# The logits' shares of two pairs of units at once, and two buffers of raw weights in place of three

### Which function is being tuned?

```python
def reference(q, k, v, w_gate, w1, w2, phi, s_w1, s_w2):
    # attention: 4 x 8 heads, 1152 keys, 64 wide; queries averaged in pairs -> 576
    x = attention(q, k, v)                      # tokens: 2304 x 512
    # first mixture: all tokens by all 8 experts, weighted by P (8 rounds of normalizing)
    P = normalized(exp(x @ w_gate))             # 2304 x 8
    out = sum(P[:, e:e+1] * (relu(x @ w1[e]) @ w2[e]) for e in range(8))   # w1[e] 512 x 1024
    # second mixture: 32 slots, 4 per expert
    logits = out @ phi                          # 2304 x 32
    d = softmax(logits, over tokens)
    slots = d.T @ out
    slot_out = relu(slots[e] @ s_w1[e]) @ s_w2[e]   # for each expert's 4 slots
    return softmax(logits, over slots) @ slot_out
```

### What does the change do?

In the first eight blocks (`JOINED`) the shares of the pairs 1 and 2, 3 and 4, 5 and 6 are computed together, behind tiles 16, 24 and 32, in place of tiles 12 and 16, 20 and 24, 28 and 32. Pair 0 stays behind tile 8 and pair 7 behind tile 33. The last block keeps its order. The two tiles that TensorE turns at the end of a joined block are both turned behind the shares at tile 32. The moved units have five places in place of four in these blocks; the fifth place takes the 4 KB of each partition that the third raw buffer of w1 had, so there are two raw buffers. The third piece of w1 is now split by ScalarE at the end of its first loop, and two rows of the tail that lay in the third raw buffer lie in the fifth place.

```diff
-    RAWS = 3
+    RAWS = 2
-    MOVED_AT = [4, 5, 2, 3]
+    MOVED_AT = [4, 5, 2, 3, 6]
+    PLACES_JOINED = len(MOVED_AT)
+    PLACES_LAST = 4
-    PARTS_AT = [4 * r + 8 for r in range(PAIRS_H - 1)] + [BLOCKS[0] * UNITS + 1]
+    BLOCK_TILES = UNITS * TMAX
+    PARTS_AT = [4 * r + 8 for r in range(PAIRS_H - 1)] + [BLOCK_TILES + 1]
+    JOINED_AT = [8 * ((r + 1) // 2) + 8 for r in range(PAIRS_H - 1)] + [BLOCK_TILES + 1]
+    JOINED = range(0, NB - 1)
...
+    def parts_at(b):
+        return JOINED_AT if b in JOINED else PARTS_AT
+    def moved_index(v):
+        return v % PLACES_JOINED if v // UNITS in JOINED else v % PLACES_LAST
+    def moved_before(v):
+        was = [x for x in range(v) if moved_index(x) == moved_index(v)]
+        return was[-1] if was else None
...
-        g_rows = [wring[:, 20, :], wring[:, 21, :], w1_raw[:, 4, :], w1_raw[:, 5, :]]
+        g_rows = [wring[:, 20, :], wring[:, 21, :], *(h_t[:, 6, 2 * i:2 * i + 2, :].rearrange("p j n -> p (j n)") for i in range(2))]
...
-            + [("raw", w1_raw[:, 0:4, :], W1_PIECES - 1)] \
+            + [("raw", w1_raw[:, 0:4, :], W1_PIECES)] \
...
 (TensorE, for each tile n, behind hidden(n))
-                if n >= 1 and by_turning(tile_unit(n - 1)):
-                    turn(n - 1)
-                if at in PARTS_AT:
-                    parts(b, PARTS_AT.index(at))
-                if b >= 1 and at + UNITS * BLOCKS[b] in PARTS_AT:
-                    parts(b - 1, PARTS_AT.index(at + UNITS * BLOCKS[b]))
+                if n >= 1 and by_turning(tile_unit(n - 1)) and (b not in JOINED if at else b - 1 not in JOINED):
+                    turn(n - 1)
+                for pair in range(PAIRS_H):
+                    if parts_at(b)[pair] == at:
+                        parts(b, pair)
+                    if b >= 1 and parts_at(b - 1)[pair] == at + BLOCK_TILES:
+                        parts(b - 1, pair)
+                if at == 0 and b - 1 in JOINED:
+                    turn(n - 2)
+                    turn(n - 1)
...
 (ScalarE, VectorE and GpSimd, in move(v))
-                if v >= len(MOVED_AT):
-                    act.wait_ge(z_made, pairs_made(v - len(MOVED_AT)))
+                was = moved_before(v)
+                if was is not None:
+                    act.wait_ge(z_made, pairs_made(was))
...
 (ScalarE, before the tiles)
-                if i in (18, 22, 34):
-                    split_w1((18, 22, 34).index(i))
+                if i in (18, 22):
+                    split_w1((18, 22).index(i))
...
             keep_phi(QUADS - 1)
+            split_w1(PIECES)
...
 (VectorE, for each tile n)
-                late = b >= 1 and at == 5
-                if n >= 1 and not late:
+                joined = at == 0 and b - 1 in JOINED
+                late = b >= 1 and at == 5 or joined
+                kept_back = b in JOINED and at == BLOCK_TILES - 1
+                if n >= 1 and not late and not kept_back:
                     put_down(n - 1)
...
+                if joined:
+                    put_down(n - 2)
                 if late:
                     put_down(n - 1)
```

More of the change, by code:

```diff
@@ L897, in moved_place @@
         def moved_place(v):
-            return h_t[:, MOVED_AT[v % len(MOVED_AT)], :, :]
+            return h_t[:, MOVED_AT[moved_index(v)], :, :]
         def block_in(v, a, c):
@@ L1700, in keep_turned @@
                 if i == 0:
-                    dve.wait_ge(z_made, pairs_made(v - len(MOVED_AT)))
+                    dve.wait_ge(z_made, pairs_made(moved_before(v)))
                 dve.tensor_copy(moved_place(v)[:, :, i * P:(i + 1) * P].rearrange("p a (j i) -> p j a i", j=FB),
@@ L1720, in move @@
                 dve.wait_ge(staged_made, tiles_staged(BLOCKS[0] * v + 1))
-                if v >= len(MOVED_AT):
-                    dve.wait_ge(z_made, pairs_made(v - len(MOVED_AT)))
+                was = moved_before(v)
+                if was is not None:
+                    dve.wait_ge(z_made, pairs_made(was))
                 for a, c in BY_DVE:
@@ L1870, in move @@
                 pool.wait_ge(staged_made, tiles_staged(BLOCKS[0] * v + 1))
-                if v >= len(MOVED_AT):
-                    pool.wait_ge(z_made, pairs_made(v - len(MOVED_AT)))
+                was = moved_before(v)
+                if was is not None:
+                    pool.wait_ge(z_made, pairs_made(was))
                 for a, c in blocks:
```

### What does the profiler show before the change?

One profiled execution on the slowest core, in us unless ns is written; L12 is line 12 of the kernel. 1 busy time (PEld: TensorE's weight loads), 2 busy tenths in 40 slices (PEclk: granted clock), 3 DMA queues, 4 the chain that ended last, 5 costly groups with the idle time before them and its releaser, 6 DMA issues.

```text
span 1603.7 us, 32346 instructions
## 1 busy us (share of the span) xinstructions
PE 1570.3 (98%) x12139; PEld 1173.8 (73%) x12139; DVE 1229.4 (77%) x1825; ACT 990.7 (62%) x1672; POOL 1033.4 (64%) x1392
## 2 busy tenths in 40 slices
PE   9999999999999999999999999999999999999966
PEld 7888888888876777777777777777777777777434
DVE  6988888888865688887888878878888888787201
ACT  3544554445547787777777777777777777777001
POOL 3799999999940377666666666666756666666000
PEclk9999999999999999999999999999999999999989
DMA  9944252342108454444444444444444544565998
GB/s 229 279 84 74 53 104 54 75 83 54 31 2 299 136 180 163 160 158 153 166 159 156 163 162 157 158 158 161 162 153 163 167 151 158 190 230 204 426 429 356
DMA packets 208203, 264.57 MB, mean 165 GB/s; under 512 B 112736, under 2 KB 115936, under 8 KB 203744
## 3 DMA queue, kind: packets, MB, share of 16 engines
q1 hardware_dynamic: 208048, 262.51, 51.3%
HBM read 256.84 MB, written 10.88 MB: 167 GB/s over the span
## 4 chain that ended last, share of the span: by engine, by line
PE 65%; DMA 3%; DVE 0%; ACT 0%; issue 0%; SPq 0%
PE ring L1322 50%; PE ring L1345 4%; PE ring L1380 4%; DMA wring<-in_moe_w_dram 3%; PE ring L1230 1%; PE ring L1241 1%; PE ring L1442 1%; PE ring L1328 1%; PE ring L1520 0%; PE ring L1465 0%; PE ring L1356 0%; ACT hring L1554 0%; PE ring L1492 0%; PE ring L1372 0%; PE ring L1358 0%; PE ring L1497 0%
## 5 line engine op out<-in xcount | busy, mean ns | idle before, releaser
L1874 POOL COPY h_t<-h_t 32x256 f32<-32x256 f32 x1072 | 602.2, 562 | 363.7 <-DVE h_t L1715 321.2
L1322 PE MATMUL ring<-w_hi,x_split 128*128 128x512 f32 x2304 | 739.8, 395 | 0.0
L1322 PEld LDWEIGHTS ring<-w_hi,x_split 128*128 128x128 f32 x2304 | 432.4, 188 | 129.7 <-issue 24.3
L1322 PE MATMUL ring<-w_lo,x_split 128*128 128x512 f32 x1152 | 450.0, 391 | 0.0
L1660 DVE TENSOR_TENSOR w_lo<-w_raw,w_hi 128x1024 fp32r<-128x1024 f32 x288 | 352.9, 1226 | 95.8 <-ACT w_hi L1547 95.6
L710 POOL TENSOR_TENSOR acc<-acc,pt 128x576 f32<-128x576 f32 x210 | 316.5, 1507 | 30.1 <-POOL acc L710 1.4
L1547 ACT ACTIVATE w_hi<-w_raw 128x1024 fp32r<-128x1024 f32 x288 | 301.9, 1051 | 0.2
L615 DVE TENSOR_REDUCE neg_part<-ring 116x2 f32<-116x768 f32 (+1 forms) x240 | 227.3, 954 | 41.2 <-PE ring L366 26.6
L1593 ACT ACTIVATE wring<-ring,pw 128x512 f32<-128x512 f32 x224 | 153.2, 687 | 153.8 <-PE ring L1322 152.6
L1322 PEld LDWEIGHTS ring<-w_lo,x_split 128*128 128x128 f32 x1152 | 216.4, 188 | 41.8
L508 ACT ACTIVATE pt<-ring 128x576 f32<-128x576 f32 x288 | 181.5, 655 | 96.2 <-PE ring L383 93.1
(11 more groups left out here) (220 smaller groups left out, 1698.0 us busy)
## 6 DMA issues: line engine op xcount, KB each, us to landing
w_raw<-in_moe_w_dram SPq DMA_DIRECT2D x288, 512.0 KB, 3.3
wring<-in_moe_w_dram SPq DMA_DIRECT2D x18, 1024.0 KB, 7.7
wring<-in_moe_w_dram SPq DMA_DIRECT2D x6, 2048.0 KB, 18.3
xraw<-in_moe_w_dram SPq DMA_DIRECT2D x6, 2048.0 KB, 20.7
q_raw<-in_q_dram SPq DMA_DIRECT2D x56, 216.0 KB, 4.7
k_raw<-in_k_dram SPq DMA_DIRECT2D x56, 144.0 KB, 4.6
v_raw<-in_v_dram SPq DMA_DIRECT2D x56, 144.0 KB, 2.9
hring<-in_moe_w_dram SPq DMA_DIRECT2D x3, 2048.0 KB, 21.4
```

Of the source, the lines that this page charges most:

```text
L1322: last = pe.matmul(h_ps[n % BANKS][:, :], a[:, k, toks], w[:, k, :], start=(k == 0 and m == 0), stop=(k == DK - 1 and m == 2))
L1874: last = pool.tensor_copy(block_out(v, a, c), block_in(v, a, c))
```

### How fast was the old version?

| what | before |
|---|---|
| time, median of 3 | 1607.5 us |
| the profiled execution: time, span | 1605.52 us, 1603.7 us |
| TensorE matmuls busy | 1570.3 us (98%) |
| VectorE busy | 1229.4 us (77%) |
| GpSimd busy | 1033.4 us (64%) |
| ScalarE busy | 990.7 us (62%) |
| mean granted clock of TensorE | 0.993 |
| from 600 to 720 us: TensorE, VectorE, ScalarE, GpSimd busy | 120.0, 101.1, 90.2, 81.8 us |
| from 600 to 720 us: DMA share, rate | 0.49, 162 GB/s |
| idle before the matmuls' weight loads in the shares (`parts`), 600 to 1470 us | 20.7 us, 63 times |

### What was expected?

The prediction took TensorE to bound the kernel, 1570.3 of 1603.7 us busy. From 1607.5 us it took off about 10 for joined shares and grouped turned tiles and added 3.5 for loads: 1601 us, range 1595 to 1610.

### Did it help?

The kernel now needs 1.0% more time.

The changed kernel takes 1623.6 us (median of 4 runs, 1621.4 to 1627.4) where the kernel before takes 1607.5 us: 1.0101 of the time before, with a 95% interval of 1.0089 to 1.0114. It is 16.1 us slower. The execution that was profiled has a time of 1627.4 us and a span of 1625.6 us, 21.9 us above the 1603.7 us of before's profile.

A forecast was written before the change was run, and what follows sets the result against it.

The forecast's parts named there:

- The saving of one join: Shares at block tiles: a pair alone costs 1.20 us, a second beside it 0.86; joining saves 0.34, 24 times 8.2 us.
- the term for the loads: Loads and splits of w1 through two raw buffers: 5.6 us against 5.5, about 3 us lost, 0.5 more at the start.
- Grouping the two turned tiles behind the shares: At each of eight block ends: one switch less, estimated at 0.2 us, 1.6 us in all.
- The way to a slower kernel that the prediction named: Two-buffer chain falls behind by 0.7 us beyond its slack in 27 long stretches: 19 us lost, 1616 us.
- the 18% for slower: Whole kernel: chance 0.18 of ending slower by over 0.2%.
- The 64% for faster: Whole kernel: chance 0.64 of ending faster by over 0.2%.

### Why was the prediction wrong?

The main cause of the measured outcome is the missing third raw buffer: with two the loads of w1 come too late. Such a buffer holds a raw piece of w1 from its load until VectorE has split it. With two buffers alone and every share where it was, the kernel took 1616.2 us against 1608.5, and the wait of ScalarE for loads rose from none to 80.9 us. With six blocks joined, going from three buffers to two took the time from 1608.8 to 1623.3 us. With eight blocks joined and two buffers it was 1623.6, and with each load cut to half its bytes 1612.0.

The saving of one join was right. A joined pair was priced at 0.34 us less than a pair alone. Measured, the step with a share of its own falls from 3.81 to 2.72 us, the next one from 2.89 to 2.72, while the step that takes the second share grows by 0.86 and the one behind it by 0.04: 0.36 us a join. Twelve such joins with three raw buffers, and nothing else joined, gained 3.8 us. The price from the trace before was good; 24 of them at once are what was not to be had.

The step that failed most is the term for the loads. The loop was written down rightly, 3.3 us landing and 1.05 and 1.23 us of splits, 5.6 us and more for two pieces, against 5.5 us for two tiles: the chain of waits afterwards shows 5.72 us against 5.44. What was wrong is what followed: that the slack ahead of the matmuls takes nearly all of it, with 3 us lost in the whole kernel. It cost 14.5 us with six blocks joined. What the sum left out is the spread of the landings. Their median is 3.3 us, but single ones in the chain are 4.73, 5.11, 6.42 and 6.62 us. With three buffers such landings were hidden: the longest in the kernel before is 6.4 us, and ScalarE waited for none. The one block of 1 to 7 without a landing over 4 us was done in 106.50 us, less than the 106.73 of before; the other six took 107.2 to 109.0. So the median loop by itself cost little there, as forecast, and the late landings cost the time: the median was used where the late ones decide. This is read from the traces; no run took the late landings away alone. The loss is not even over the blocks. The first, without products between its tiles, lost 3.6 us; it lost 4.7 and 5.7 us with two buffers where it was not joined, so joining is not the reason there. The last, with 1 MB loads between the pieces, took 5.5 us more, 1.3 of them for a share and a turned tile that were moved into it.

The second step that failed is one that was not in the sum at all: what the removed pause had been good for. The share behind tile 28 and the turned tile ahead of tile 32 gave GpSimd 1.6 us to finish the move of a unit and to split the next block's tokens. Without them TensorE waits for that split. With three raw buffers and six joined blocks the step behind tile 31 is 4.22 us, where 2.72 were due without the wait. That is 1.5 us a block, and a block's three joins gain 1.1: the kernel took 1608.8 us against 1608.5. More than half of this wait is a collision. GpSimd's subtraction took 2.15 us, and not 1.3, where it began during VectorE's split of w1. At the one joined block end where GpSimd began first it took 1.28 us, and the step was 3.35 us, not 4.22. With the third join of each block, at tile 32, and the regrouped turned tiles taken back, the wait was gone and the kernel took 1603.5 us against 1607.3. When GpSimd was told to split the first tile's tokens earlier, TensorE's wait moved to the second tile and the kernel took 1617.4 us.

Grouping the two turned tiles behind the shares had been given 0.2 us a block. The step behind tile 31 would fall by 0.36 us without the turned tile, but behind tile 0 it rises by 1.27 where the second share is 0.86, so the turned tile costs 0.41 there: nothing is gained by the grouping.

The way to a slower kernel that the prediction named was the right one in kind: a load chain behind by 0.7 us more than its slack in each of 27 long stretches, 1616 us. The changed kernel has 24 such stretches (three in each of eight blocks), and its 1623.6 us lie 7.6 us above that figure: the waits for GpSimd at the block ends were in neither sum. The whole way had no more than the 18% for slower. The 64% for faster did not follow from a loop that the prediction itself had found to be too long.

The Trainium skill has the load in "DMA: Bandwidth & Descriptors", section "Anatomy of one DMA — SWDGE (gpsimd) path": about 2 us that do not depend on the size, and the rest by bytes. That fit is for DMAs issued by GpSimd, and this kernel's are issued by SyncE, but the traces agree in kind: half of the bytes took a load only from 3.3 to 2.7 us. By these two sizes about 2.1 us do not depend on the bytes (an estimate, 2 x 2.7 - 3.3), most of the loop's first term.

### What carries over to other kernels?

When a buffer is given up, add up the loop through the ones that are left (load, what reads it, the release, the next load) and compare it with the shortest time in which the work asks for that many pieces, not with the mean over a block. Take the late landings for it, not the median. Here the loop was the longer one, 5.72 us against 5.44, and with its late landings it cost 7.7 to 14.5 us. And before a pause of the busiest engine is taken out, ask which other engine used it to catch up: here one pause of 1.1 us (and a turned tile) carried GpSimd over the block's end, and a change that leaves them in place is the one that gained. Look also at what will then run side by side: GpSimd's subtraction came to start 0.2 us behind VectorE's, and not ahead of it, and that was the larger part of the wait.

### What did the runs show of the hardware?

GpSimd's subtraction of 128 x 512 took 1.30 us in the kernel before and up to 2.15 us at the joined block ends with three raw buffers. In one case it started at 1160.43, 0.2 us behind a subtraction of VectorE that reads two operands from SBUF:

```profile
1160.23 1.23 DVE L1686 TENSOR_TENSOR w_lo<-w_raw,w_hi 128x1024 fp32r<-128x1024 f32 x1
```

VectorE's ended at 1161.46, and GpSimd's at 1162.58, 1.1 us behind it; the 0.85 us more are most of the 1.03 us of overlap. The Trainium skill ("SBUF — State Buffer", section "Who interferes with whom") says that a VectorE instruction with two SBUF inputs and a GpSimd one that reads SBUF take turns at a shared port, and that the later one waits. The eight traces of this case agree. They hold 128 such subtractions of GpSimd. The 101 that began with no such instruction of VectorE under way took 1.26 to 1.30 us. The other 27 took longer, by how long VectorE's still ran:

| VectorE's still runs for | GpSimd's subtraction took | times |
|---|---|---|
| 0.25 us | 1.41 to 1.42 us | 6 |
| 0.59 to 0.60 us | 1.72 to 1.75 us | 5 |
| 1.02 to 1.04 us | 2.15 to 2.16 us | 11 |
| 1.18 us | 2.30 to 2.31 us | 5 |

It goes the other way too: where GpSimd's began first, VectorE's took up to 2.29 us in place of 1.23. In both directions the later one grew by 0.1 to 0.2 us less than the overlap. No run was made for this alone, but the kernel with twelve joins has these subtractions start before VectorE's at the block ends, and there they took 1.30 us.

GpSimd's moves often stand behind 1.80 us of idle time in the traces. That is no delay of GpSimd: it waits there for VectorE's transpose of the unit's second tile. In the run with three raw buffers that transpose ended at 1154.84, and the move began at 1154.90, 0.06 us later:

```profile
1154.14 0.70 DVE L1741 STREAM_TRANSPOSE h_t<-hring 128x512 f32<-128x512 f32 x1
```
